# Attention of a clustered-attention and MoE kernel: scores computed with keys on partitions, softmax sums inverted by logarithm, exponential and a Newton step

**Profile.** The page is one execution under the profiler, slowest core; times in us unless marked ns, Lnnn a source line. Parts: engine busy times, 40 slices in busy tenths (PEclk is TensorE's granted clock), DMA queues, the critical chain, the costliest instruction groups (busy, mean ns, idle before and its releaser), DMA issues.

```text
span 978.9 us, 15299 instructions
## 1 busy us (share of the span) xinstructions
PE 928.0 (95%) x5483; PEld 826.9 (84%) x5483; DVE 535.7 (55%) x995; ACT 407.0 (42%) x589; POOL 115.3 (12%) x123
## 2 busy tenths in 40 slices
PE   2999999999999999999999996499999999999995
PEld 2999999999999888888888885388888888888884
DVE  4477787787786644355443644254343444435374
ACT  3455665665665522234333422134343342434320
POOL 3010010010010000000500140500000000004162
PEclk9999999999999999999999998599999999999998
DMA  7014214214520522333523342534342634537364
GB/s 208 1 42 125 83 40 123 83 40 123 164 91 1 172 86 100 114 105 113 173 87 127 105 152 86 162 130 154 136 161 86 204 97 153 179 107 244 131 214 156
DMA packets 74052, 118.88 MB, mean 121 GB/s; under 512 B 6970, under 2 KB 37690, under 8 KB 74016
## 3 DMA queue, kind: packets, MB, share of 16 engines
q1 hardware_dynamic: 69088, 104.08, 33.0%
q0 software_dynamic: 4928, 14.35, 4.2%
HBM read 89.12 MB, written 29.39 MB: 121 GB/s over the span
## 4 chain that ended last, share of the span: by engine, by line
PE 94%; DVE 2%; DMA 1%; ACT 1%; POOL 1%; issue 1%; SPq 1%; POOLq 0%; DVEq 0%
PE psum L719 13%; PE psum L777 10%; PE psum L779 10%; PE psum L778 10%; PE psum L791 9%; PE psum L793 9%; PE psum L792 9%; PE psum L709 7%; PE psum L696 4%; PE psum L697 4%; PE psum L925 2%; PE psum L672 2%; PE psum L789 1%; PE psum L788 1%; PE psum L881 1%; PE psum L684 1%
## 5 line engine op out<-in xcount | busy, mean ns | idle before, releaser
L791 PE MATMUL psum<-down_hi,hid_hi 128*128 128x512 f32 x384 | 151.3, 394 | 0.0
L792 PE MATMUL psum<-down_lo,hid_hi 128*128 128x512 f32 x384 | 149.8, 390 | 0.0
L793 PE MATMUL psum<-down_hi,hid_lo 128*128 128x512 f32 x384 | 149.8, 390 | 0.0
L719 PEld LDWEIGHTS psum<-vx,probs_t 128*128 128x128 f32 x1152 | 143.6, 195 | 0.1
L719 PE MATMUL psum<-vx,probs_t 128*128 128x65 f32 x1152 | 141.3, 273 | 0.0
L982 ACT ACTIVATE probs<-psum,neg_max 128x768 f32<-128x768 f32 x96 | 86.5, 901 | 91.6 <-DVE neg_max L1219 91.2
L1114 ACT ACTIVATE hid_hi<-psum 128x448 fp32r<-128x448 f32 x64 | 34.8, 544 | 185.5 <-PE psum L779 185.4
L1474 DVE SCALAR_TENSOR_TENSOR hid_lo<-psum,hid_hi 128x384 fp32r<-128x384 f32 x64 | 35.6, 556 | 123.9 <-ACT hid_hi L1114 123.9
L1219 DVE TENSOR_REDUCE neg_max<-psum 128x1 f32<-128x768 f32 x96 | 91.6, 954 | 16.9 <-PE psum L697 16.9
L777 PE MATMUL psum<-sx_hi,up_hi 128*128 128x448 f32 x256 | 94.7, 370 | 0.0
L778 PE MATMUL psum<-sx_lo,up_hi 128*128 128x448 f32 x256 | 94.4, 369 | 0.0
(11 more groups left out here) (181 smaller groups left out, 1549.1 us busy)
## 6 DMA issues: line engine op xcount, KB each, us to landing
raw<-in_moe_w SPq DMA_DIRECT2D x64, 512.0 KB, 4.3
raw<-in_moe_w_in SPq DMA_DIRECT2D x24, 512.0 KB, 3.4
raw<-in_moe_w_out SPq DMA_DIRECT2D x24, 512.0 KB, 5.1
slot_x<-zeros SPq DMA_DIRECT2D x7, 1024.0 KB, 5.6
raw_q<-in_q SPq DMA_DIRECT2D x32, 192.0 KB, 3.3
raw_k<-in_k SPq DMA_DIRECT2D x32, 192.0 KB, 3.7
slot_rows<-slot_x SPq DMA_DIRECT2D x8, 768.0 KB, 5.4
slot_y<-y_sb SPq DMA_DIRECT2D x7, 768.0 KB, 3.9
```

The costliest lines, as they stand in the source:

```text
L719: last = mm(psum[:, 6, i * VW:(i + 1) * VW], probs_t[:, i % 2, j // 3, (j % 3) * P:(j % 3 + 1) * P], vx[:, s, j], start=(j == 0), stop=(j ...
L791: mm(dst, hid_hi[:, f % 2, cols], down_hi[:, slot, f % GP], start=(f == 0), stop=False)
L792: mm(dst, hid_hi[:, f % 2, cols], down_lo[:, slot, f % GP], start=False, stop=False)
L793: return mm(dst, hid_lo[:, f % 2, cols], down_hi[:, slot, f % GP], start=False, stop=(f == pieces - 1))
```

**Timings so far.**

| quantity | value |
|---|---|
| time, median of 3 runs (lowest to highest) | 977.73 us (977.4 to 978.22) |
| profiled execution's own time, and its span | 980.6 us, 978.9 us |
| busy over the span: PE, PEld, DVE, ACT, POOL | 928.0, 826.9, 535.7, 407.0, 115.3 us |
| 50 to 100 us: PE, DVE, ACT, POOL busy; granted clock | 50.00, 38.69, 29.70, 6.75 us; 1.00 |
| 150 to 200 us: the same | 50.00, 38.55, 31.59, 4.50 us; 1.00 |
| 250 to 300 us: the same | 50.00, 38.99, 29.33, 5.33 us; 1.00 |
| 0 to 25 us: the same | 7.08, 10.72, 8.40, 9.13 us; 1.00 |

**Reference program.**

```python
# q, k, v: (2, 8, 768, 64), centroids: (8, 16, 64), all float32
q_assign = argmax(q_n . c_n);  k_assign = argmax(k_n . c_n)
mask = q_assign[:, :, :, None] == k_assign[:, :, None, :]
scores = scale * np.matmul(q, k.transpose(0, 1, 3, 2))
scores = np.where(mask, scores, -1000000000.0)
scores = scores - np.max(scores, axis=-1, keepdims=True)
attn = np.exp(scores)
attn = attn / (np.sum(attn, axis=-1, keepdims=True) + 1e-09)
x = np.matmul(attn, v)      # then (1536, 512)
# a dense feed-forward layer 512 -> 2048 -> 512 on x, then a
# top-2 of 8 mixture of experts, 512 -> 1024 -> 512 each
```

**Modification.** All engines' attention programs are rewritten. A unit of work is now 128 keys against 384 queries of one head, so a head has 12 units. TensorE computes `turned` scores, keys on partitions: a product of high parts with the mask rows and six more rows that carry the negated row maxima, and a product of low parts. ScalarE writes the exponential of it straight to `probs`, the moving side of one float32 matmul whose stationary side holds 64 columns of V and 64 columns of ones; it streams 386 columns. To get the maxima, the scores with queries on partitions are still computed, from the high parts alone; VectorE reduces them, TensorE turns the six columns of maxima and VectorE spreads them into rows of `qa`. The transposes of probabilities and of finished pairs, and the copies of the turned probabilities, are gone.

The sums now stand in 64 partitions x 384 columns. ScalarE copies them, takes Ln and then Exp of the negated logarithm; GpSimd and VectorE do one Newton step, and VectorE multiplies. GpSimd no longer scales q and no longer copies V. Three slots replace two for `qa`, `ka`, `qb`, `kb`, and the heads are unrolled in place of a loop over pairs. Ahead of the first scores TensorE runs 15 bf16 matmuls of zeros. Some setup instructions are reordered.

The core of the diff (blank lines left out):

```diff
+        raw_q = alloc(attn, "raw_q", [P, S], F32)
+        raw_k = alloc(attn, "raw_k", [P, S], F32)
+        probs = alloc(attn, "probs", [P, SLOTS, WIDE], F32)
+        vx = alloc(attn, "vx", [P, 2, J, P], F32)
...
-            def turn_probs(tile, i, first):
-
-                pe.wait_ge(probs_ready, tile + 1)
-                for half in range(2):
-                    if not first:
-
-                        pe.wait_ge((turned_act, turned_dve)[half], tile)
-                    for j in range(3):
-                        src = probs[:, i % 2, (3 * half + j) * P:(3 * half + j + 1) * P]
-                        last = nc.tensor.transpose(psum[:, 4 + half, j * P:(j + 1) * P], src, ident[:])
-                    last.then_inc(turned, 1)
-
-            def values(n, s, i, first=False):
-
-                if i == 0:
-                    pe.wait_ge(v_ready, n + 1)
-                    if not first:
-                        pe.wait_ge(head_out, n)
-                for j in range(J):
-                    last = mm(psum[:, 6, i * VW:(i + 1) * VW], probs_t[:, i % 2, j // 3, (j % 3) * P:(j % 3 + 1) * P],
-                              vx[:, s, j], start=(j == 0), stop=(j == J - 1))
-                last.then_inc(pv_done, 1)
-
...
+            def scores(m, i):
                 if i == 0:
-                    pe.wait_ge(prep_free, u)
-                p = i % 2
-                cols = slice(i * P, (i + 1) * P)
+                    pe.wait_ge(prep_free, prep[f"turn {m}"] + 1)
+                ahead_of_max = 0 if m else 2
+                if m or i > ahead_of_max:
+                    pe.wait_ge(max_ready, J * m + i - ahead_of_max)
                 for half in range(2):
-                    keys = slice(half * HALF, (half + 1) * HALF)
-                    dst = psum[:, 2 * p + half, 0:HALF]
-                    mm(dst, qa[0:D + C, s, cols], ka[0:D + C, s, keys], start=True, stop=False)
-                    last = mm(dst, qb[:, s, cols], kb[:, s, keys], start=False, stop=True)
+                    last = mm(psum[:, score_bank(m, i) + half, 0:HALF], qa[0:D + C, m % SLOTS, i * P:(i + 1) * P],
+                              ka[0:D + C, m % SLOTS, half * HALF:(half + 1) * HALF], start=True, stop=True)
                 last.then_inc(scores_ready, 1)
...
+            def turn_max(m, use, tiles):
+                pe.wait_ge(max_ready, J * m + tiles)
+                pe.wait_ge(prep_free, prep[use])
+                nc.tensor.transpose(psum[0:J, 7, 0:P], neg_max[:, m % 2], ident[:]).then_inc(prep_ready, 1)
+            def turned(n, u, rows_set=None):
+                half, c = divmod(u, J)
+                at = UNITS * n + u
+                if rows_set is not None:
+                    pe.wait_ge(max_rows, rows_set)
+                if at >= SLOTS:
+                    pe.wait_ge(probs_ready, at - SLOTS + 1)
+                dst = bank(2 + at % SLOTS)[:, 0:HALF]
+                keys, queries = slice(c * P, (c + 1) * P), slice(half * HALF, (half + 1) * HALF)
+                mm(dst, ka[0:ROWS, n % SLOTS, keys], qa[0:ROWS, n % SLOTS, queries], start=True, stop=False)
+                mm(dst, kb[:, n % SLOTS, keys], qb[:, n % SLOTS, queries], start=False, stop=True)\
+                    .then_inc(turned_scores, 1)
+            def values(n, u):
+                half, c = divmod(u, J)
+                at = UNITS * n + u
+                if n == 0 and u == 0:
+                    pe.wait_ge(consts_pool, 8)
+                if u == 0:
+                    pe.wait_ge(v_in[n % 2], DMA * (n // 2 + 1))
+                if c == 0 and n:
+                    pe.wait_ge(head_out, 2 * (n - 1) + half + 1)
+                pe.wait_ge(probs_ready, at + 1)
+                mm(psum[:, 5 + half, 0:WIDE], vx[:, n % 2, c], probs[:, at % SLOTS], start=(c == 0),
+                   stop=(c == J - 1)).then_inc(unit_done, 1)
+            def ahead(n, u):
+                if u + 2 < UNITS:
+                    turned(n, u + 2)
+                elif n + 1 < HEADS:
+                    turned(n + 1, u + 2 - UNITS, n + 2 if u + 2 == UNITS else None)
...
+            def head(n):
+                for u in range(UNITS):
+                    ahead(n, u)
+                    values(n, u)
+                    if n + 1 < HEADS:
+                        if u in (0, 2, 4, 6):
+                            scores(n + 1, 2 + u // 2)
+                        elif u == 8:
+                            turn_max(n + 1, f"max {n + 1}", J)
+                    if n + 2 < HEADS:
+                        if u == 1:
+                            similarity(n + 2)
+                        elif u == 6:
+                            turn_onehot(n + 2)
+                        elif u in (9, 11):
+                            scores(n + 2, (u - 9) // 2)
+            def idle_rows(count):
+                for _ in range(count):
+                    mm(bank(4), ident_b[:], zeros[:].bitcast(BF16)[:, 0:CT], start=True, stop=True)
+            pe.wait_ge(zeros_set, 1)
+            idle_rows(6)
+            similarity(0)
+            idle_rows(6)
+            turn_onehot(0)
+            idle_rows(3)
+            for i in range(J):
+                scores(0, i)
+            turn_max(0, "max 0", J)
+            turned(0, 0, 1)
+            turned(0, 1)
+            first_head()
+            for n in range(1, HEADS):
+                head(n)
...
+            pe.wait_ge(pair_lo_ready, PAIRS)
+            pe.wait_ge(head_out, 2 * HEADS - 1)
+            chunk(0, None)
+            pe.wait_ge(pair_lo_ready, 2 * PAIRS)
...
+            def exps(n, u):
+                at = UNITS * n + u
+                act.wait_ge(turned_scores, at + 1)
+                if at >= SLOTS:
+                    act.wait_ge(unit_done, at - SLOTS + 1)
+                copy(probs[:, at % SLOTS, 0:HALF], psum[:, 2 + at % SLOTS, 0:HALF], ACT.Exp, scale=float(D) ** -0.5)\
+                    .then_inc(probs_ready, 1)
+            def reciprocals(n, half):
+                act.wait_ge(unit_done, UNITS * n + (half + 1) * J)
+                if n:
+                    act.wait_ge(head_out, 2 * (n - 1) + half + 1)
+                if n or half:
+                    act.wait_ge(recip_ready, 2 * n + half)
+                copy(less_sum[own(n)], psum[other(n), 5 + half, 0:HALF], ACT.Copy, scale=-1.0, bias=-1e-9)\
+                    .then_inc(sum_ready, 1)
+                act.wait_ge(sum_ready, 2 * n + half + 1)
+                copy(log_sum[own(n)], less_sum[own(n)], ACT.Ln, scale=-1.0).then_inc(log_ready, 1)
+                act.wait_ge(log_ready, 2 * n + half + 1)
+                copy(near[own(n)], log_sum[own(n)], ACT.Exp, scale=-1.0).then_inc(near_ready, 1)
+            def pair_hi(n, half):
+                act.wait_ge(head_out, 2 * n + half + 1)
+                copy(xt_hi[:].rearrange("p c n -> p (c n)")[:, x_columns(n, half)], head_x[:, half], ACT.Copy)\
                     .then_inc(pair_hi_ready, 1)
...
+            def head(n):
+                for u in range(UNITS):
+                    next_exps(n, u)
+                    if u == 0:
+                        reciprocals(n - 1, 1)
+                    elif u in (2, 4) and n % 2 == 0:
+                        pair_hi(n - 1, u // 2 - 1)
+                    elif u == 6:
+                        reciprocals(n, 0)
+                    elif u == 7 and n + 2 < HEADS:
+                        cluster_rows(n + 2)
+                    elif u >= 10 and n + 3 < HEADS:
+                        rows(n + 3, u - 10)
+                    if n == HEADS - 1 and u in (1, 3, 5, 8):
+                        x = (1, 3, 5, 8).index(u)
+                        split(0, x // 2, x % 2, True)
+            rows(0, 0)
+            rows(0, 1)
+            nc.scalar.preload_act_table_set(EXP_AND_LN)
+            cluster_rows(0)
+            rows(1, 0)
+            rows(1, 1)
             exps(0, 0)
-            exps(1, 1)
-            pair(0, True, False)
-            with act.Fori(1, PAIRS - 1) as g:
-                pair(g, False, False)
-            pair(PAIRS - 1, False, True)
+            first_head()
+            for n in range(1, HEADS):
+                head(n)
...
+            def row_max(m, i):
+                held = score_bank(m, i)
+                dve.wait_ge(scores_ready, J * m + i + 1)
+                dv.tensor_reduce(neg_max[:, m % 2, i:i + 1], psum[:, held:held + 2, 0:HALF], AX.XY, ALU.max, negate=True)\
+                    .then_inc(max_ready, 1)
+            def max_to_rows(m, use, first, count):
+                full = (J, count, P)
+                dve.wait_ge(prep_ready, prep[use] + 1)
+                dv.scalar_tensor_tensor(
+                    out=qa[TOP:ROWS, m % SLOTS, first * P:(first + count) * P].rearrange("r (j q) -> r j q", q=P),
+                    in0=psum[0:J, 7, 0:P].rearrange("r (o q) -> r o q", o=1).broadcast_to(full), scalar=LARGEST,
+                    in1=own_tile[0:J, first:first + count].rearrange("r (j o) -> r j o", o=1).broadcast_to(full),
```

(213 more changed lines are left out.)

320 lines of the change are left out of this document (153 added, 167 removed).

**Forecast.** TensorE was taken to bound attention; its stream would shrink by 26 us, less 5 us for bursts and 0 for the start, a gain of 21 us. Predicted 957 us, 80% range 945 to 972 us.

**Effect.** Run time went down by 0.51%.

The changed kernel takes 973.37 us (median; 972.38 to 975.35) against 977.73 us before; the ratio is 0.9949 with a 95% interval of 0.9932 to 0.9966. That is 4.4 us less where 21 us were forecast, and outside the range of 945 to 972 us. The two profiled executions took 980.6 and 974.34 us, which is 6.3 us apart and a little more than the medians are.

What follows compares the result with a forecast made beforehand.

Steps and rivals of the forecast that it cites:

- TensorE's work per head: In attention, TensorE was taken to be busy throughout and to bound the stage, with a head of about 16.4 us.
- The sum itself: TensorE's stream in attention: 57 + 5 + 34 - 69 - 2 + 1 = 26 us less.
- the old scores: Score matmuls for the maxima on TensorE: two of four matmuls kept, 34 us where 68 us stood.
- the values: Value matmuls on TensorE: about the same cost, 192 units taking 120 us where 121 us stood.
- The pace of a float32 matmul with 386 columns: Value matmuls on TensorE: float32 records run at the transposes' pace, two records of 386 columns taking 0.62 us.
- The strong rival: Value matmuls: 386 columns take 0.62 us a record, values rise some 115 us, time near 1070 us; slower given 0.10.
- Both fit, but in bursts; 0.3 us a head: VectorE's and ScalarE's work fits each head, but reciprocals and cluster rows delay the next exponential; charged 5 us.
- The start: Start of attention: six maxima precede the first turned score, at about 25.5 us or 1 us behind; charged 0.

**Why the prediction was wrong.**

**TensorE's work per head: right, though not by its sum.** The forecast replaced transposes, scores and values by turned scores and wide values and named 16.4 us of TensorE work a head. With the row maxima made nearly free on VectorE, and nothing changed on TensorE, a steady head takes 16.39 us and TensorE is busy in all of 50 to 250 us. The kernel then takes 951.3 us. The sum itself, 26 us less over 16 heads, gives 16.7 us from the old 18.35 us; the measured stream is 2.0 us a head shorter, some 31 us in all. Two of its terms were off and partly cancel: the old scores were put at 68 us, where 96 tiles of the 0.79 us that the forecast itself read make 76 us, and the values cost 5 us more than put down (192 units of 0.645 in place of 0.62 us).

**The pace of a float32 matmul with 386 columns: right.** It was forecast at 0.62 us from the pace of the transposes (0.1 us per 128 columns gives 0.60 us) and takes 0.645 us. The strong rival, that 65-column records were bound by their columns and that the kernel would take 1070 us, did not come true; the old records of 65 columns took as long as those of 128 columns of the transposes.

**"Both fit, but in bursts; 0.3 us a head": this is the step that failed.** TensorE waits for VectorE's row maxima, and that is the main cause of the missing gain: 17.6 us where the forecast charged 5 us. The forecast compared VectorE's sum of work with the head, found room, and charged 5 us for ScalarE's bursts. Measured, TensorE loses 17.63 - 16.39 = 1.25 us in each steady head. Over the 15 heads behind the first, from the first turned score of head 1 to the dense layer, that is 262.1 us against 244.5 us with nearly free maxima: 17.6 us. They stand ahead of the score matmuls: in 12 of 31 places looked at these start 0.93 to 1.14 us behind the values ahead of them, while with nearly free maxima it is never over 0.39 us. The profile prints only 7.3 us of idle TensorE from 60 to 290 us, 0.56 us a head, so the distance of starts is the better measure: at 164.09 us scores start 0.94 us behind values whose two records take 0.645 us, and no idle time is printed. From 60 to 290 us VectorE is busy 178.6 of 230 us, 78%, so there was room in the sum and not in the order. The scores of the next head use one pair of PSUM banks: a pair of score matmuls must wait until the maximum (0.95 us) of the pair before has been taken, VectorE's program puts the head result (the division by the sums, 1.4 us), a splitting of rows into high and low parts (1.0 us) or the cluster search (2 us) between two maxima, and TensorE's program puts the same score matmuls between units that have all they need. The chain of waits of the changed kernel shows both engines taking turns. Columns: start us, length us, piece.

```profile
162.56 0.61 DVE head_x L1381
163.17 0.87 DVE neg_max L1354
164.03 0.93 DVE qb L1321
164.96 0.88 DVE neg_max L1354
165.84 0.04 issue
165.88 0.62 PE psum L739 x2
```

Taking the maxima over 16 keys in place of 768, 0.17 in place of 0.95 us each, gave 22 us (973.4 to 951.3 us). That the order counts was seen from the other side: with one maximum moved ahead of the head result, the same work in another order, the steady head grew from 17.6 to 17.9 us and the kernel took 977.1 us.

**GpSimd's part: not in the forecast.** Some VectorE instructions that run beside GpSimd's are stretched. In the changed kernel's timelines (VectorE above, GpSimd below):

```profile
147.95 1.54 DVE L1321 SCALAR_TENSOR_TENSOR kb<-ka,split_k,raw_k 128x768 fp32r<-128x768 f32 x1
...
150.58 1.09 DVE L1378 SCALAR_TENSOR_TENSOR recip<-off,near 64x384 f32<-64x384 f32 x1
```

```profile
147.68 0.99 POOL L584 TENSOR_TENSOR off<-less_sum,near 64x384 f32<-64x384 f32 x1 [6.64 <-ACT near L1080]
150.27 0.99 POOL L591 TENSOR_TENSOR xt_lo<-head_x,xt_hi 128x384 fp32r<-128x384 f32 x1 [1.60 <-ACT xt_hi L1085]
```

Alone the two VectorE instructions take 1.0 and 0.55 us. With GpSimd idle in attention (no Newton step, and the low part of the result set to zero by ScalarE), a steady head took 17.34 us and the kernel 970.75 us, so this is 0.3 of the 1.25 us. The Trainium skill's page "GPSIMD Engine Reference", section Specifications, says that GpSimd shares its SBUF interfaces with VectorE and that VectorE instructions with two SBUF inputs contend with it; the trace agrees, since both stretched instructions read two operands from SBUF (the rows and their raw form; `off` and `near`), while the maxima, which read PSUM, stay between 0.939 and 0.959 us throughout.

**The start: the first head was put at nothing, and it failed too.** The first turned score was forecast where the first turning of probabilities had stood, at 25.5 us, or 1 us behind it; it came at 23.9 us, at least 1.6 us earlier. But from there to the first turned score of head 1 (54.53 us) the changed kernel takes 30.6 us, and the kernel before takes 24.9 us between the same places, the first turnings of probabilities of head 0 and head 1 (25.52 and 50.38 us). So at head 1 the changed kernel is 4.2 us behind. The forecast priced a first head like the others. Four to 5 us of it were one wait in the order: with two ScalarE instructions of the first head moved forward by three units it took 25.8 us and the kernel 969.3 us. Another part is TensorE's pace. Matmuls of 384 columns start 0.32 us apart from 24.4 to 26 us, from 40 to 45 us and again from 56 to 58 us, and 0.18 us apart for most of the time between these stretches. The windows of 5 us of the changed kernel say the same; columns: stretch, length, busy us of PE, PEld, DVE, ACT and POOL, granted clock, DMA share, GB/s.

```profile
25.00:30.00 5.00, 5.00 (x22) 4.08 (x22) 0.92 (x1) 1.93 (x4) 0.00 (x0) 0.67 0.54 145
...
40.00:45.00 5.00, 5.00 (x13) 3.78 (x13) 1.52 (x2) 2.51 (x5) 0.99 (x1) 0.50 0.50 147
```

The granted clock is 0.67 from 25 to 30 us and 0.50 from 40 to 45 us. The level of 0.50 is 1.2 GHz and 1.00 is 2.4 GHz, and each slow stretch came behind ones in which TensorE stood idle for VectorE: 1.98 and 1.10 us ahead of the first, 1.54 and 0.27 us ahead of the second, 1.05, 1.05 and 1.10 us ahead of the third. How the rest of the first head splits between clock and waits stays open. Filling its first pause with 14 matmuls of zeros brought full pace there and shortened the first head by 2.8 us, but delayed the turning of the maxima by 2.4 us.

**The sum.** Attention ends 6.8 us earlier in the trace: the start gives 1.6 us, the first head loses 5.8 us, and the 15 heads behind it gain 11.0 us (273.1 us before, 262.1 us after). Without the waits for the maxima these heads would take 244.5 us and gain 28.6 us. The 17.6 us between are the larger part of the gain that is missing, and VectorE's maxima and what stands between them are its cause; the first head is the smaller part.

**What to carry to other kernels.**

When work is taken from the engine that bounds a stage, compare with the new, shorter period not only the sum of each other engine but every hand-over through a single buffer: here a pair of score matmuls, its maximum and VectorE's longest block between two maxima. An engine that is 78% busy can hold up one that should be at 100%, and reordering it by eye can make things worse, as the moved maximum did by 3.8 us. A prologue in which several engines hand work to each other is costed by its own chain, and matmuls of zeros that keep the clock up must not stand ahead of an instruction that something waits for.

**What the runs showed of the hardware.**

- A float32 matmul is two records; with 386 columns they take 0.32 us each (0.84 ns a column), with 65 columns 0.105 us each (1.6 ns a column), no faster than a transpose of 128 columns (0.1 us). So the 65-column records were not paced by their columns.
- The granted clock in the windows does not show every slow stretch. Without the zeros ahead of the first scores it reads 1.00 in each window of 5 us from 15 to 40 us, while 384-column matmuls start 0.32 us apart until 37 us, as at the level of 1.2 GHz. In the first 40 us the distance of starts is the surer sign. In the kernel before, that slow pace lasted until about 43 us, with the same reading of 1.00.
- GpSimd's work stretches VectorE instructions with two SBUF operands, 1.00 to 1.54 us and 0.55 to 1.09 us, or is stretched by them. Where GpSimd's product started first (147.68 us, VectorE's splitting at 147.95 us), it took 0.99 us and the splitting 1.54 us. Where they started together (165.74 and 165.75 us), the splitting took 1.00 us and the product 1.87 us. So of the two instructions that met, one kept its time and the other paid for both.
